# Attention stage of a fused attention and mixture-of-experts kernel: five edits to the order of small operations

## The diff under test

- `phi(n)` on VectorE goes from step 3 (in the last pair, 4) of its pair to step 1.
- The row-sum weights of pair n (`weights_l`) go from step 4 of pair n to step 2 of pair n + 1; in the last pair they stay.
- The first value product (`average(n - 1, [0])`) goes from the end of step 0 to step 1, in front of the second, and `average_first` goes behind both.
- For query tiles 2 and 3 the two mask products of the score follow both heads' products; before, each followed its own head's.
- `phi` and `ot_sb` are padded to 640 columns, zero in the new ones, and `back` runs on 128 rows for the last tile also (before, 64).

```diff
+            dve.memset(phi[:, :, S:QT * P], 0.0)
+            dve.memset(ot_sb[:, S:QT * P], 0.0)
...
-                    if n < NP and i == (3 if n < NP - 1 else 4):
+                    if n < NP and i == 1:
                         phis(n)
+                    if i == 2 and 1 <= n < NP:
+                        weights_l(n - 1)
...
-                    if i == 4 and n < NP:
+                    if i == 4 and n == NP - 1:
                         weights_l(n)
...
-                        if i >= 2:
+                    if i >= 2:
+                        for h in range(2):
                             last = mm(s_ps[p][h][:, i * P:W], identb[:, :], maskb[:, :], start=False, stop=True)
-                    if i < 2:
+                    else:
...
-                mm(mix_ps(n, i)[0:R, 2 * (D + 1):4 * (D + 1)], phi[:, p, i * P:i * P + R],
+                mm(mix_ps(n, i)[:, 2 * (D + 1):4 * (D + 1)], phi[:, p, i * P:(i + 1) * P],
                    mz_sb[:, p, :, :].rearrange("p h d -> p (h d)"), start=True, stop=True)
-                pe.transpose(mix4(n, i)[0:R, 0:2, 0:D], ot_sb[:, i * P:i * P + R], ident[:, :]).then_inc(mixed_pe, 1)
+                pe.transpose(mix4(n, i)[:, 0:2, 0:D], ot_sb[:, i * P:(i + 1) * P], ident[:, :]).then_inc(mixed_pe, 1)
...
                     if 1 <= n <= NP:
-                        if i == 1:
+                        if i == 1 and n < NP:
+                            average(n - 1, [0, 1])
+                            average_first(n - 1)
+                        if i == 1 and n == NP:
+                            average(n - 1, [0])
                             average_first(n - 1)
                             average(n - 1, [1])
...
                     if 1 <= n <= NP:
-                        if i == 0:
-                            average(n - 1, [0])
                         if i == 3:
                             back(n - 1, 1)
```

More of the change, by code:

```diff
@@ L157, in build @@
         mz_sb = sb("mz_sb", [P, 2, 2, D + 1], F32)
-        phi = sb("phi", [P, 2, S], F32)
+        phi = sb("phi", [P, 2, QT * P], F32)
         prob = sb("prob", [P, 2, 1024], F32)
@@ L162, in build @@
         wts = sb("wts", [P, 2, QT, 4], F32)
-        ot_sb = sb("ot_sb", [P, S], F32)
+        ot_sb = sb("ot_sb", [P, QT * P], F32)
         mixed = sb("mixed", [P, 2, 4, D], F32)
@@ L988, in phis @@
                 dve.wait_ge(q_relu, n + 1)
-                dve.scalar_tensor_tensor(phi[:, n % 2, :], qexp[:, :], 1.0, q_sb[:, n % 2, :], ALU.min, ALU.add).then_inc(phi_ok, 1)
+                dve.scalar_tensor_tensor(phi[:, n % 2, 0:S], qexp[:, :], 1.0, q_sb[:, n % 2, :], ALU.min, ALU.add).then_inc(phi_ok, 1)
             rc = [0]
@@ L1454, in back @@
             def back(n, i):
-                t, p, R = n * QT + i, n % 2, rows(i)
+                t, p = n * QT + i, n % 2
                 if i == 0:
```

## The computation

```python
def _attn_ref(q, k, v, M_prev, z_prev, beta):
    scores = scale * np.matmul(q, k.transpose(0, 1, 3, 2))
    scores = np.where(causal, -1000000000.0, scores)
    scores = scores - scores.max(-1, keepdims=True)
    a = np.exp(scores)
    a /= a.sum(-1, keepdims=True) + 1e-09
    local = np.matmul(a, v)
    q_p = phi(q)                     # where(x > 0, x, exp(x) - 1) + 1
    mem_ret = np.einsum('bhsd,bhde->bhse', q_p, M_prev)
    mem_norm = np.einsum('bhsd,bhd->bhs', q_p, z_prev)[..., None] + 1e-06
    g = 1.0 / (1.0 + np.exp(-beta))[None, :, None, None]
    return g * mem_ret / mem_norm + (1 - g) * local
# then: logits = x @ w_gate, one expert per token, relu(x @ w1[e]) @ w2[e],
#       and (h - tanh(h)) @ w_out with h = that @ w_in
```

## Where the time went without the edit

| | before |
|---|---|
| time, median of 3 runs | 1008.4 us (1006.79 to 1009.63) |
| profiled execution, span | 1005.8 us |
| TensorE busy (PE) | 977.6 us, 97% |
| VectorE busy (DVE) | 649.9 us, 65% |
| ScalarE busy (ACT) | 501.9 us, 50% |
| GpSimd busy (POOL) | 464.9 us, 46% |
| attention stage, by the timeline | up to about 262 us of the span |

### Its profile

How to read it: one execution, slowest core, us unless ns; L and a number is a source line. 1 busy time by engine, 2 the same in 40 slices (tenths; PEclk the granted TensorE clock), 3 DMA queues, 4 the chain that set the end, 5 groups by cost and what they waited for, 6 DMA issues and landing times.

```text
span 1005.8 us, 16736 instructions
## 1 busy us (share of the span) xinstructions
PE 977.6 (97%) x5424; PEld 810.8 (81%) x5425; DVE 649.9 (65%) x1254; ACT 501.9 (50%) x1050; POOL 464.9 (46%) x333
## 2 busy tenths in 40 slices
PE   6999999899989999999999999999999999999998
PEld 3667667576768888888888878999999999999997
DVE  4787786866766544444444448777777777777664
ACT  5777777677531412002220156565565565655653
POOL 3565585666684984205735157232232322322222
PEclk8999999999899999999999999999999999999999
DMA  9455464472674934215571210010010110200000
GB/s 215 122 161 133 118 190 132 127 226 82 224 260 145 366 126 163 89 42 189 206 313 42 73 53 1 2 64 0 2 63 1 32 32 1 63 2 1 32 1 32
DMA packets 51015, 103.73 MB, mean 103 GB/s; under 512 B 7424, under 2 KB 16640, under 8 KB 50432
## 3 DMA queue, kind: packets, MB, share of 16 engines
q1 hardware_dynamic: 35216, 58.06, 19.5%
q10 hardware_dynamic: 12816, 35.33, 9.7%
q0 software_dynamic: 2912, 9.44, 3.0%
HBM read 82.62 MB, written 20.19 MB: 102 GB/s over the span
## 4 chain that ended last, share of the span: by engine, by line
PE 84%; DVE 9%; DMA 2%; issue 2%; POOL 1%; SPq 1%; ACT 0%; DVEq 0%; ACTq 0%; POOLq 0%
PE scores L1650 6%; PE scores L1652 6%; PE scores L1651 6%; PE average L1558 4%; PE average L1560 4%; PE average L1559 4%; PE scores L1549 4%; PE scores L1548 4%; PE average L1439 4%; PE scores L1547 4%; PE average L1667 2%; PE mix L1668 2%; PE turned L1667 2%; PE average L1668 2%; PE turned L1668 2%
## 5 line engine op out<-in xcount | busy, mean ns | idle before, releaser
L643 POOL TENSOR_TENSOR g_lo<-g,g_hi 128x384 fp32r<-128x384 f32 x96 | 98.0, 1020 | 274.9 <-ACT g_hi L860 274.3
L606 POOL TENSOR_TENSOR ring<-ring 128x2048 fp32r<-128x2048 f32 x28 | 128.3, 4614 | 92.7 <-ACT ring L789 77.5
L789 ACT ACTIVATE ring<-ring 128x2048 fp32r<-128x2048 f32 x28 | 52.2, 1908 | 175.5 <-PE average L1560 75.5
L1650 PE MATMUL scores<-yt_hi,w_in_hi 128*128 128x384 f32 x384 | 131.1, 341 | 1.7 <-DVE yt_lo L1293 1.7
L1652 PE MATMUL scores<-yt_hi,w_in_lo 128*128 128x384 f32 x384 | 129.5, 337 | 0.0
L850 ACT ACTIVATE sq<-scores 128x384 f32<-128x384 f32 x96 | 47.2, 491 | 164.2 <-PE scores L1652 164.2
L1651 PE MATMUL scores<-yt_lo,w_in_hi 128*128 128x384 f32 x384 | 128.8, 335 | 0.0
L1285 DVE COPY_PREDICATED ser<-big,th 128x384 f32<-128x384 int32 x96 | 119.1, 1241 | 3.3
L1280 DVE TENSOR_TENSOR ser<-ser,sq 128x384 f32<-128x384 f32 x96 | 55.9, 582 | 95.9 <-ACT ser L853 95.9
L669 ACT ACTIVATE prob<-scores,nmx 128x128 f32<-128x128 f32 (+3 forms) x128 | 66.4, 525 | 46.2 <-DVE nmx L940 44.3
L1547 PE MATMUL scores<-ring,xt_hi 128*128 x200 | 81.2, 406 | 1.0 <-DVE xt_lo L1132 0.8
(11 more groups left out here) (291 smaller groups left out, 2489.7 us busy)
## 6 DMA issues: line engine op xcount, KB each, us to landing
ring<-in_w ACTq DMA_DIRECT2D x12, 2048.0 KB, 9.3
q_sb<-in_qt SPq DMA_DIRECT2D x46, 288.0 KB, 3.4
k_sb<-in_kt SPq DMA_DIRECT2D x32, 288.0 KB, 4.2
xin<-x_sorted SPq DMA_DIRECT2D x27, 256.0 KB, 2.9
y_sorted<-y_sb SPq DMA_DIRECT2D x25, 256.0 KB, 2.3
v_sb<-in_v SPq DMA_DIRECT2D x16, 256.0 KB, 2.9
ring<-in_w SPq DMA_DIRECT2D x8, 512.0 KB, 5.2
ring<-in_w SPq DMA_DIRECT2D x2, 2048.0 KB
```

The source lines that it names most:

```text
L606: pool.tensor_tensor(ring[:, ring_at(k), 1, part], ring[:, ring_at(k), 1, part].bitcast(F32), ring[:, ring_at(k), 0, part].bitcast(F32), A ...
L643: pool.tensor_tensor(g_lo[:, t % GRING, :], g32[:, t % 2, :], g_hi[:, t % GRING, :].bitcast(F32), ALU.subtract).then_inc(g_lo_ok, 1)
L1650: mm(ff_h(t), w_h, yt_hi[:, j % 2, c, :], start=c == 0, stop=False)
```

## Timing with the edit

About level: a run takes 0.48% more time than it did.

The changed kernel takes 1014.05 us (median of 6 runs, 1013.26 to 1015.31) against 1009.44 us for the kernel before (6 runs, 1006.79 to 1011.5): a ratio of 1.0048 with a 95% interval of 1.0035 to 1.0061, so slower by about half a percent. The profiled execution spans 1011.4 us against 1005.8 us.

The account below looks back on a forecast made before the run. The prediction took TensorE to bound the attention, held up in every pair by waits for VectorE. Waits of 6 us plus hand-overs of 4 us made 10 us off, nearly all kept: 998.5 us, range 992.5 to 1005 us.

Parts of the forecast that it names:

- The failed step: VectorE in the attention: phi (0.88 us) and three few-column weight operations fit idle times of 0.93 and 0.87 us before maxima.
- 6 us for TensorE's waits: Attention: TensorE's waits on VectorE's mix, 4.1 us before the way back and 1.8 us before the first value product, nearly gone.
- 4 us for hand-overs between weight loads: TensorE, 15 pairs: fewer hand-overs between unlike weight loads, at most 2.5 + 2.5 + 3 = 8 us, half counted.
- 3 and 2.5 us on them at most: TensorE hand-overs over 15 pairs: masks 0.1 us a tile in two tiles, padded half-wide last tile 0.17 us a pair.
- 1.25 us of hand-over and a share of the waits: First value product: 0.17 us hand-over a pair, at most 2.5 us, half counted; its bank also free a step later.
- strongest way to no gain: Step 1: VectorE waits for later first-tile products, fourth-tile maxima slip 0.2 us a pair, weight conversions set experts' start; about 1011 us.

## Review

### Why the prediction was wrong: moved VectorE operations wait for GpSimd

The prediction was 998.5 us, range 992.5 to 1005, with a chance of 0.06 for slower; the measured time is 1014.05 us against 1009.44, slower by 0.48%.

**The main cause.** The change moves two VectorE operations, phi and the row-sum weights, to steps where GpSimd runs its 2.7 us operations on k_lo and q_st (the low parts of keys and queries). Each of the two reads two tensors in SBUF, and each stands still until GpSimd's operation is over. In the changed kernel phi takes 3.06 us on average (0.78 before) and the middle one of the three weight operations 0.78 us (0.32 before), which makes VectorE's busy time 40.6 us longer. That the partner sets it is shown by a run that halved GpSimd's q_st: the ten-column operation beside it fell from 2.52 to 1.29 us. The Trainium skill, "SBUF — State Buffer", section "Who interferes with whom", states it: a VectorE instruction with two SBUF inputs contends with a GpSimd instruction that reads SBUF. By its section "SBUF: two separate sides" the loser blocks for the whole instruction. The trace agrees with both: phi ended 0.61 us behind k_lo, and the weights 0.02 us behind q_st. VectorE's maxima, which read PSUM alone, did not suffer: in the kernel before those of the fourth tile took 1.23 us with k_lo beside them, and 1.21 us in the changed kernel after k_lo had ended.

**Where the time went.** With both operations in their old places the rest of the change took 1000.78 us. Moving phi as well brought it to 1003.84 us, and moving the weights on top to the 1014.05 us of the whole change: in this order the weights cost 10 us and phi 3 us. By the traces with and without it, phi's move even shortened the ordinary pairs, by 5.5 us in all, and lost 6.7 us in the last one. There it met six GpSimd operations in a row and took 7.3 us in the changed kernel, and TensorE waited 4.4 us. The changed kernel was 1.1 us ahead of the kernel before at the start of these six operations and 6.7 us behind at the first product of the experts. No run put phi back in the last pair alone, so the price of that one stop is read from the traces.

**The failed step.** It was "their new places lie right before maxima for which VectorE sat idle for 0.93 and 0.87 us, so phi fits there, and the weights do too". The idle times were read rightly, but the durations were those of the old places, and they did not hold beside GpSimd's work: in a typical pair phi took 2.95 us and the ten-column operation 1.21 us. Only VectorE's timeline was put beside the change, and GpSimd's rows for the same microseconds carried the answer: k_lo and q_st fill 2.7 us each around those places. Even a mild sign was there: in the kernel before, one phi took 0.88 us beside a 0.47 us addition on GpSimd, against 0.75 at the median.

**The smaller operation cost most.** With the three short weight operations alone moved, the kernel took 1029.81 against 1009.45 us (2.0% slower); with phi alone moved, 1011.79 against 1009.08 us (0.3% slower), though phi's stops are longer in sum. The likely reason is what follows each. The weights sit in step 2, right in front of the maxima of the last tile, and those start the long chain of maxima, exponentials and mixes that TensorE waits for; in that run two waits of 0.91 and 0.66 us followed within one pair. Phi's place in step 1 has more room behind it, except in the last pair. In the changed kernel a late phi makes the weights start 1.46 us into q_st, and they wait 1.2 us. With phi put back and the weights left moved they started 0.17 us into it and took 2.5 us, a pair lasted 15.3 us in place of 14.6, and the kernel rose from 1014 to 1018 us.

**The gains were real.** The prediction allowed 6 us for TensorE's waits, which it credited mainly to the moves on VectorE, and 4 us for hand-overs between weight loads. With both VectorE moves undone the kernel took 1000.78 against 1009.08 us, 0.72% or about 7 us by the ratio faster. Nearly all of it is the value products' move, alone 1003.03 against 1009.28 us. It takes away the wait before the first product, which was 1.8 us, and halves the 4.1 us before the way back, so part of what was credited to VectorE's moves belongs to TensorE's own. Phi's move can gain too: placed in GpSimd's pause, and left in its old place in the last pair, it took the kernel from 1000.78 to 997.77 us. The masks (ratio 0.9988, interval up to 1.0003) and the padding (0.9986) were worth 1.2 and 1.4 us by their ratios, the first not clear of zero. The prediction had put 3 and 2.5 us on them at most and counted half, 1.5 and 1.25 us, which fits. For the value products it had 1.25 us of hand-over and a share of the waits, and they brought nearly all of the 7 us.

**The named way to slower.** The prediction's strongest way to no gain said the later products of the first tile would hold VectorE up and give 1011 us. That the number lies near is luck, for the reason was wrong: VectorE does wait for those products (7.5 us over 15 pairs in the changed kernel), but the move that makes them late is the one that gained 0.7%. It was the only way to slower that the prediction named, and GpSimd had no part in it.

**The sum.** Against the kernel before, TensorE's edits give -0.7%. With the weights moved first, their move adds 1.7% (0.9928 to 1.0101) and phi's takes 0.5% off again (to 1.0048); with phi moved first, it adds 0.2% (to 0.9951) and the weights 1.0%. The two moves are not independent, and the weights are the dear one in either order.

**What stays open.** TensorE's granted clock was lower in the slowed kernels: 0.984 on average in the runs of the changed kernel and 0.981 with the weights alone moved, against 0.989 to 0.990 in the kernel before. Over 1011 us the first is a shortfall of about 6 us, as much as the whole loss; it is a bound, since a low clock costs nothing while TensorE waits. A mean clock as low as that need not make a slow kernel: with the weights alone put back it was 0.985, and the time 1003.84 us. In the changed kernel the granted clock was 0.53 from 256 to 262 us, right behind the wait of 4.4 us, where the kernel before had 1.00, so some of the loss in the last pair is the clock's. No run separated its part in the whole from the stops themselves.

### What to carry to other kernels

Before an operation is moved into idle time of its engine, look at what the other engines run in those same microseconds; for a VectorE operation with two SBUF inputs, look at GpSimd's timeline, in the odd pairs (the first, the last) as well as in a typical one. The size of the operation did not tell its price here: ten columns waited for 2.5 us, and cost more than 576 columns elsewhere. If several edits come together, time them apart: here one gained 0.7%, one lost 2% by itself, and TensorE's edits with phi in GpSimd's pause between k_lo and q_st and the weights in their old place took 997.8 us, 1.1% under the kernel before.

### What the runs showed of the hardware

VectorE did not get in between GpSimd's back-to-back operations here. In the last pair of the changed kernel phi meets six of them in a row; from the timeline of GpSimd and VectorE:

```profile
247.30 7.44 POOL L537 TENSOR_TENSOR ring<-ring 128x512 fp32r<-128x512 f32 x6
...
248.07 7.29 DVE L991 SCALAR_TENSOR_TENSOR phi<-qexp,q_sb 128x576 f32<-128x576 f32 x1
```

Phi ends at 255.36, 0.62 us behind the last of the six (254.74), and a wait of 4.4 us on TensorE, the longest of the attention, ends 1.3 us later. With the weights moved between k_lo and q_st in every pair, they met the same row in the last pair and took 4.09 us.

The block went both ways. In the changed kernel with the weights put back, phi began 0.14 us before k_lo in some pairs; then it kept its 0.74 us and GpSimd's k_lo took 3.16 us in place of 2.67.

```profile
58.91 0.74 DVE L991 SCALAR_TENSOR_TENSOR phi<-qexp,q_sb 128x576 f32<-128x576 f32 x1
59.05 3.16 POOL L519 TENSOR_TENSOR k_lo<-k_sb,k_hi 128x1152 fp32r<-128x1152 f32 x1 [1.12 <-ACT k_hi L703]
```

TensorE's clock fell in some pairs and not in others. In the run with the weights alone moved, the granted clock was 0.75 in the stretch from 56.8 to 60.8 us and 0.82 in the next four, and in between TensorE's products ran at the lower of its two levels (1.2 GHz): from its timeline, a product of 256 columns there and one pair later (the next one like it starts 0.21 us behind the first and 0.12 us behind the second).

```profile
58.86 0.42 PE L1344 MATMUL scores<-k_lo,q_st 128*128 128x256 f32 x1
...
75.61 0.28 PE L1344 MATMUL scores<-k_lo,q_st 128*128 128x256 f32 x1
```

TensorE had just waited twice for VectorE, 0.91 and 0.66 us, and the same two waits stood in the next pair, where the clock stayed at 1.00; what made the difference is not shown. The pair with the low clock lasted 16.8 us, from one weight operation to the next, and the following one 15.8 us, against 14.3 us for a pair of the kernel before, also at 1.00. So read, the stops cost about 1.5 us in these two pairs, and the low clock about 1 us more in the first.
